# Clustered attention with two feed-forward stages: the softmax division moved from VectorE to ScalarE and GpSimd, and the order of some steps changed

## The diff under test

In the heads 0 to 13 VectorE no longer divides. ScalarE copies the undivided outputs from PSUM into `normal` (`copy_back`), after the copy of the cluster scores in step 4 and after the probabilities' copy in step 1, and GpSimd multiplies by the reciprocal of the sums where it used to copy. In the heads 14 and 15 VectorE still divides. `copy_key_onehots` is split in two: the first half stands ahead of the copies of the probabilities in step 1 (behind them in the first head), the second half behind the exponential of that step. TensorE makes the last product of the head before (`prob_values(h - 1, 5)`) ahead of the scores of step 0. In the first head the row maximum of the fourth tile stands ahead of the score maximum and best clusters of head 1, and the labels and one-hots of head 1 stand behind the first low halves of the probabilities; TensorE transposes these one-hots one step later. The loads of the first expert's chunks 1, 2 and 3 are started in heads 2, 5 and 8 ahead of the operands' splits, and no longer behind head 2 and behind the last pieces of the splits in heads 3 and 5.

```diff
--- before.py
+++ after.py
@@ -78,6 +78,7 @@
 PIECES = 4
 PIECES_AT = (2, 4, 8, 10)
 CHUNK_AT = (3, 4, 7, 9)
+HIGH_AT = (2, 5, 8)
 
 
 def build(nc, q, k, v, centroids, w_gate, w_ogate, w1, w2, w_in, w_out, out):
@@ -423,9 +424,6 @@
                                           weights[:, 0, 0, at].bitcast(F32), ALU.subtract)
                 if j == PIECES - 1:
                     last.then_inc(w_ready, 1)
-                    if c + 2 < CPU:
-                        pool.wait_ge(w_ready, c + 1)
-                        load_hi(0, c + 2)
 
             def split_operands(h, b, u):
 
@@ -470,9 +468,12 @@
             def spread(h, g):
 
                 pool.wait_ge(norm_done, 2 * h + g + 1)
+                pool.wait_ge(rsum_done, 2 * h + 2)
                 c = slice(g * HALF, (g + 1) * HALF)
-                pool.tensor_copy(glog_h[:, c, h // H, h % H], normal[:, g, :, D:])
-                pool.tensor_copy(x_sb[:, c, h // H, h % H * D:(h % H + 1) * D], normal[:, g, :, 0:D])\
+                pool.tensor_tensor(glog_h[:, c, h // H, h % H], normal[:, g, :, D:],
+                                   rsum[:, 1, c].unsqueeze(2).broadcast_to([P, HALF, 2 * E]), ALU.mult)
+                pool.tensor_tensor(x_sb[:, c, h // H, h % H * D:(h % H + 1) * D], normal[:, g, :, 0:D],
+                                   rsum[:, 1, c].unsqueeze(2).broadcast_to([P, HALF, D]), ALU.mult)\
                     .then_inc(spread_done, 1)
 
 
@@ -488,6 +489,8 @@
                     place_gates(0, 0, True)
                 if h + 1 < BH:
                     place_gates(h + 1, 1 - u, h == 0)
+                if h in HIGH_AT:
+                    load_hi(0, HIGH_AT.index(h) + 1)
                 if h + 2 < BH:
                     split_operands(h + 2, 0, u)
                     split_operands(h + 2, 1, u)
@@ -511,8 +514,6 @@
             attend(1, 0, 1)
             for h in range(2, BH):
                 attend(h, h // 2, h % 2)
-                if h == 2:
-                    load_hi(0, 1)
 
             pool.wait_ge(token_split, 2)
             pool.wait_ge(r_step, R_SLOTS)
@@ -591,15 +592,16 @@
                 act.wait_ge(tr_done, 2 * h + b + 1)
                 act.activation(whole[:, b], x_bank[bank], ACT.Copy, scale=qscale[:, 0:1]).then_inc(whole_done, 1)
 
-            def copy_key_onehots(h, u):
-
-                act.wait_ge(oh_tr, h + 1)
-                act.wait_ge(k_low, 16 * (h + 1))
-                for j in range(2):
-                    t = B2 + HALF * j
-                    last = act.activation(qk_t[D:D + NC, u, t:t + HALF, :].rearrange("p t n -> p (t n)"),
-                                          x_ps[64 * j + 32:64 * j + 32 + NC, :], ACT.Copy, scale=-MASKED)
-                last.then_inc(oh_done, 1)
+            def copy_key_onehots(h, j, u):
+
+                if j == 0:
+                    act.wait_ge(oh_tr, h + 1)
+                    act.wait_ge(k_low, 16 * (h + 1))
+                t = B2 + HALF * j
+                last = act.activation(qk_t[D:D + NC, u, t:t + HALF, :].rearrange("p t n -> p (t n)"),
+                                      x_ps[64 * j + 32:64 * j + 32 + NC, :], ACT.Copy, scale=-MASKED)
+                if j == 1:
+                    last.then_inc(oh_done, 1)
 
             def copy_cluster_scores(h):
                 act.wait_ge(ct_done, h + 1)
@@ -613,6 +615,13 @@
                                bias=nmax[:, k:k + 1], accum_out=sums[:, u, c, 0:1])\
                     .then_inc(exp_done, 1)
 
+            def copy_back(n):
+
+                act.wait_ge(back_done, n + 1)
+                if n >= 2:
+                    act.wait_ge(spread_done, n - 1)
+                act.activation(normal[:, n % 2], back_ps, ACT.Copy).then_inc(norm_done, 1)
+
             def copy_outputs(n, steps, first):
 
                 act.wait_ge(pv_done, steps)
@@ -624,19 +633,27 @@
                 un = 1 - u
                 for s in range(QT):
                     n = QT * h + s
+                    if s == 1 and ahead >= 1 and not first:
+                        copy_key_onehots(h + 1, 0, un)
                     for t in range(2):
                         act.wait_ge(pt_done, 2 * n + t + 1)
                         if t == 0 and not (first and s < 2):
                             act.wait_ge(pv_done, n - 1)
                         act.activation(p_t[:, s % 2, 0, t], pt_ps[:, t], ACT.Copy).then_inc(pth_done, 1)
-                    if s == 1 and ahead >= 1:
-                        copy_key_onehots(h + 1, un)
+                    if s == 1 and first:
+                        copy_key_onehots(h + 1, 0, un)
+                    if s == 1 and 2 * h - 1 < SPREAD and not first:
+                        copy_back(2 * h - 1)
                     if s == 4 and ahead >= 2:
                         copy_cluster_scores(h + 2)
+                    if s == 4 and 2 * h < SPREAD:
+                        copy_back(2 * h)
                     if s < HALF:
                         expo(h, HALF + s, u)
                     elif ahead >= 1:
                         expo(h + 1, s - HALF, un)
+                    if s == 1 and ahead >= 1:
+                        copy_key_onehots(h + 1, 1, un)
                     if s == 0 and not first:
                         copy_outputs(2 * h - 1, n, False)
                     if s == 3:
@@ -653,7 +670,8 @@
             copy_cluster_scores(0)
             for b in range(2):
                 first_high(1, b, FIRST_BANKS[1][b])
-            copy_key_onehots(0, 0)
+            for j in range(2):
+                copy_key_onehots(0, j, 0)
             expo(0, 0, 0)
             expo(0, 1, 0)
             copy_cluster_scores(1)
@@ -917,25 +935,21 @@
 
             def reciprocals(h, u):
                 dve.wait_ge(exp_done, QT * (h + 1))
+                if h:
+                    dve.wait_ge(spread_done, min(2 * h, SPREAD))
                 dve.tensor_reduce(rsum[:, 0, :], sums[:, u], AX.X, ALU.add).then_inc(rsum_done, 1)
                 dve.wait_ge(rsum_done, 2 * h + 1)
                 dve.reciprocal(rsum[:, 1, :], rsum[:, 0, :]).then_inc(rsum_done, 1)
                 dve.wait_ge(rsum_done, 2 * h + 2)
 
-            def normalise(h, g, direct, early_group, rows=back_ps):
-
+            def normalise(h, g, rows=back_ps):
 
                 n = 2 * h + g
                 dve.wait_ge(back_done, n + 1)
                 c = slice(g * HALF, (g + 1) * HALF)
-                if direct:
-                    parts = [(glog_h[:].rearrange("p c b h e -> p c (b h e)")[:, c, 2 * E * h:2 * E * (h + 1)],
-                              slice(D, BACK)),
-                             (x_sb[:, c, h // H, h % H * D:(h % H + 1) * D], slice(0, D))]
-                else:
-                    if not early_group:
-                        dve.wait_ge(spread_done, n - 1)
-                    parts = [(normal[:, g], slice(0, BACK))]
+                parts = [(glog_h[:].rearrange("p c b h e -> p c (b h e)")[:, c, 2 * E * h:2 * E * (h + 1)],
+                          slice(D, BACK)),
+                         (x_sb[:, c, h // H, h % H * D:(h % H + 1) * D], slice(0, D))]
                 for dst, part in parts:
                     width = part.stop - part.start
                     last = dve.tensor_tensor(dst, rows[:, :, part],
@@ -963,8 +977,8 @@
                 for s in range(QT):
                     if s == 1 and ahead >= 1:
                         copy_query_onehots(h + 1, 1, un)
-                    if s == 1 and not first:
-                        normalise(h - 1, 1, ahead == 0, isinstance(h, int) and h < 2)
+                    if s == 1 and ahead == 0:
+                        normalise(h - 1, 1)
                     if s == 5 and ahead >= 2:
                         highest_score(h + 2)
                         best_clusters(h + 2)
@@ -975,11 +989,14 @@
                                           ALU.subtract).then_inc(ptl_done, 1)
                     if s == 3:
                         reciprocals(h, u)
-                    if s == 4:
-                        normalise(h, 0, ahead < 2, first, back_ps if ahead else last_back)
+                    if s == 4 and ahead < 2:
+                        normalise(h, 0, back_ps if ahead else last_back)
                     if s == 5 and ahead >= 2:
                         highest_label(h + 2)
                         one_hot(h + 2)
+                    if s == 0 and first:
+                        highest_label(1)
+                        one_hot(1)
                     if s < 2:
                         rowmax(h, 4 + s)
                     elif ahead >= 1:
@@ -1006,11 +1023,9 @@
                 copy_query_onehots(0, j, 0)
             for c in range(3):
                 rowmax(0, c, c)
+            rowmax(0, 3)
             highest_score(1)
             best_clusters(1)
-            rowmax(0, 3)
-            highest_label(1)
-            one_hot(1)
             attend(0, 0, True, 3)
             attend(1, 1, False, 3)
             for i in range(1, BH // 2 - 2):
```

(6 more changed lines are left out.)

## The computation

```python
# attention: 2 batches x 8 heads, 768 queries and keys, 64 wide, 16 clusters for each head
q_assign = argmax(q_n @ c_n.T); k_assign = argmax(k_n @ c_n.T)
scores = scale * q @ k.T
scores = where(q_assign == k_assign, scores, -1e9)
scores = scores - max(scores, axis=-1)
attn = exp(scores)
attn = attn / (sum(attn, axis=-1) + 1e-9)      # the division
x = attn @ v
# mixture of 8 experts, one for each of 1536 tokens: 512 -> 1024 -> 512, scaled by two gates
# feed-forward: 512 -> 2048 -> 512
```

## Where the time went without the edit

| what | value |
|---|---|
| median of three runs | 816.43 us |
| the profiled execution, its own time | 816.88 us |
| its span in the profile | 814.8 us |
| attention: first to last turning of outputs (L1386) | 33.7 to 283.5 us |
| PE busy, 60 to 84 us | 24.00 of 24.00 us |
| PEld, DVE, ACT, POOL busy, 60 to 84 us | 22.31, 21.49, 20.95, 15.58 us |
| PE, DVE, ACT busy, 12 to 24 us | 10.69, 8.15, 7.21 of 12.00 us |
| PE, DVE, ACT busy, 24 to 36 us | 11.06, 10.94, 10.12 of 12.00 us |
| granted TensorE clock, 0 to 276 us | 1.00 |

### One profiled run, no edit

How to read it: one execution, slowest core, us unless ns; L and a number is a source line. 1 busy time by engine, 2 the same in 40 slices (tenths; PEclk the granted TensorE clock), 3 DMA queues, 4 the chain that set the end, 5 groups by cost and what they waited for, 6 DMA issues and landing times.

```text
span 814.8 us, 12685 instructions
## 1 busy us (share of the span) xinstructions
PE 787.0 (97%) x4282; PEld 667.6 (82%) x4283; DVE 450.0 (55%) x807; ACT 373.5 (46%) x726; POOL 328.7 (40%) x321
## 2 busy tenths in 40 slices
PE   7999999999999859999999999999999999999996
PEld 4899999999998637888888888888888888888885
DVE  6898888888998863122122122235455444554443
ACT  4888888887888544232232222212222322332222
POOL 2345654464542057598857766674000100010001
PEclk9999999999999959999999999999999999999998
DMA  7675767456524077789769769583000100010001
GB/s 159 154 198 138 159 166 181 91 105 164 112 60 107 10 258 280 233 310 336 270 225 345 244 229 347 206 291 99 1 1 1 51 1 1 0 52 1 1 0 52
DMA packets 69426, 114.87 MB, mean 141 GB/s; under 512 B 30272, under 2 KB 33856, under 8 KB 68352
## 3 DMA queue, kind: packets, MB, share of 16 engines
q1 hardware_dynamic: 53568, 70.17, 30.4%
q0 software_dynamic: 15808, 44.04, 16.1%
HBM read 92.37 MB, written 6.29 MB: 121 GB/s over the span
## 4 chain that ended last, share of the span: by engine, by line
PE 93%; ACT 3%; DVE 2%; DMA 1%; issue 0%; POOL 0%; POOLq 0%; SPq 0%; ACTq 0%
PE ps L1625 16%; PE ps L1579 16%; PE ps L1537 13%; PE ps L1557 13%; PE ps L1356 7%; PE ps L1374 4%; PE ps L1342 4%; PE ps L1343 4%; PE ps L1372 4%; PE ps L1386 3%; PE ps L1547 2%; PE ps L1304 1%; PE ps L1283 1%; PE ps L1314 1%; PE ps L1510 1%; PE ps L1274 1%
## 5 line engine op out<-in xcount | busy, mean ns | idle before, releaser
L412 POOL TENSOR_TENSOR weights<-raw_w,weights 128x2048 fp32r<-128x2048 f32 x34 | 157.3, 4631 | 50.9 <-DMA weights<-in_moe_w 36.9
L1625 PE MATMUL ps<-weights,g_t 128*128 128x512 f32 x576 | 141.0, 394 | 0.3 <-DVE g_t L1205 0.3
L1579 PE MATMUL ps<-y_t,weights 128*128 128x512 f32 x564 | 136.9, 391 | 0.0
L1625 PEld LDWEIGHTS ps<-weights,g_t 128*128 128x128 f32 x576 | 107.3, 188 | 24.7 <-DVE g_t L1177 0.8
L1579 PEld LDWEIGHTS ps<-y_t,weights 128*128 128x128 f32 x564 | 105.8, 188 | 23.6 <-POOL weights L412 0.2
L1537 PE MATMUL ps<-weights,x_t 128*128 x456 | 112.2, 402 | 1.1 <-ACT x_t L705 1.1
L1557 PE MATMUL ps<-weights,h_t 128*128 x456 | 109.3, 395 | 0.0
L974 DVE TENSOR_TENSOR p_t<-ps,p_t 128x384 fp32r<-128x384 f32 x192 | 97.7, 551 | 19.3 <-ACT p_t L631 17.4
L564 POOL DMA_INDIRECT out<-y_sb,order_u x12 | 11.7, 979 | 233.9 <-ACT y_sb L811 232.2
L1537 PEld LDWEIGHTS ps<-weights,x_t 128*128 128x128 f32 x456 | 85.8, 192 | 19.6 <-issue 1.6
L631 ACT ACTIVATE p_t<-ps 128x384 fp32r<-128x384 f32 x192 | 83.9, 489 | 38.0 <-PE ps L1356 36.3
(11 more groups left out here) (191 smaller groups left out, 1021.3 us busy)
## 6 DMA issues: line engine op xcount, KB each, us to landing
raw_w<-in_moe_w SPq DMA_DIRECT2D x32, 1024.0 KB, 6.8
weights<-in_moe_w POOLq DMA_DIRECT2D x28, 1024.0 KB, 9.4
qk_t<-qk_t SPq DMA_DIRECT2D x47, 192.0 KB, 3.2
qk_t<-qk_t SPq DMA_DIRECT2D x16, 384.0 KB, 4.0
raw_w<-in_moe_w_in SPq DMA_DIRECT2D x4, 1024.0 KB, 6.0
weights<-in_moe_w_in POOLq DMA_DIRECT2D x4, 1024.0 KB, 7.9
raw_w<-in_moe_w_out SPq DMA_DIRECT2D x4, 1024.0 KB, 8.1
weights<-in_moe_w_out POOLq DMA_DIRECT2D x4, 1024.0 KB, 12.6
```

Of the source, the lines that this page charges most:

```text
L412: pool.tensor_tensor(weights[:, unit % 2, 1, c * CHUNK:(c + 1) * CHUNK], low_chunk(unit, c), high_chunk(unit, c).bitcast(F32), ALU.subtrac ...
L1579: last = mm(ps[:, UP_BANKS[n % 2], :], wi[:, a, k, f * P:(f + 1) * P], y_ts[g % 2][:, b, k, :], start=(k == 0 and j == 0), stop=(k == KC - ...
L1625: last = mm(ps[:, t, :], g_t[:, n % 2, a, t * P:(t + 1) * P], wo[:, b, f, :], start=(f == 0 and j == 0), stop=(f == FC2 - 1 and j == 2))
```

## Measured

Change in run time: -0.52%.

The changed kernel takes 812.26 us, the median of six runs (811.74 to 812.89), against 816.43 us before, here also the median of six runs: a ratio of 0.9948 with a 95% interval of 0.9937 to 0.9958, 4.2 us faster. The profiled execution took 812.4 us, its span is 810.6 us.

The account below looks back on a forecast made before the run. TensorE was taken to bound the attention from 36 to 250 us, VectorE the first head. Gains of 2.4 us over 14 heads and 0.5 us, rounded to 3.1 with the last heads, gave 816.4 - 3.1 = 813.3 us, range 811.3 to 816.2.

Parts of the forecast that it names:

- The step on the division: VectorE's division in each half head: its 0.41 us were claimed to be off the path in themselves.
- The step on the two waits: Step 1: TensorE's weight loads wait only twice a head, 0.2 us each, 4.7 us in 13 heads; 0.17 us a head won.
- the wait ahead of the turning: Step 1, for ScalarE's copy of the outputs: this copy no longer waits, so the turning starts about 0.16 us earlier per head.
- the wait for the emptied bank: Step 1, ahead of the first product into bank 6: most of this 0.2 us wait was expected to stay.
- the bank's copy: ScalarE in step 1: the copy freeing bank 6 comes behind half the one-hots and two copies of probabilities.
- The step on the first head: First head: VectorE is the path, and reordering its work wins its 0.5 us of idle time before 27.83 us.
- The last heads: End of the attention: they round the summed gain of 2.9 us up to 3.1 us.
- The strongest way to slower: ScalarE becomes the path: one-hots and two copies delay exponentials 0.3 us in 14 heads, 4 us; 818 us; slower 0.09.

## Looking back

### Why the prediction held in its number and not in all of its steps

The forecast was 813.3 us, 811.3 to 816.2, and faster with a chance of 0.72; 812.26 us was measured, 4.2 us less than before. The sum had three terms: 0.17 us in each of 14 heads, 0.5 us in the first head, and 0.2 us in the last ones.

**The main cause.** Most of the gain lies in step 1 of each head, which went from 3.07 to 2.80 us; 0.09 us is given back in step 2, so a head went from 16.43 to 16.25 us. Heads 1 to 12 won 2.2 us of the 4.2 in this way, and the heads 13 to 15 another 0.6 us. Step 1 ends with TensorE's products into a PSUM bank that must have been emptied. Ahead of them stand, one behind the other, the last product of the head before, ScalarE's copy of the outputs, TensorE's turning of them, and the division. At the same time the row maximum, the one-hots, the division and the low halves of the probabilities (0.95, 1.14, 0.41 and 1.01 us) come one after another on VectorE. Both chains have to be shortened at once, and three parts of the change did that together: TensorE's new order, the division moved, and the copy of the key one-hots split in two. With TensorE's new order alone the kernel took 818.81 us, with the division moved alone 825.46 us, with these two together and the copy of the key one-hots left whole 826.09 us, all slower than the 816.75 us beside them; with everything but TensorE's order it took 818.37 us. TensorE's order with the split copy, but with the division left on VectorE, was not run; the split changes ScalarE's order only, and that VectorE would still come late there is argued from the first of these runs.

**The step on the division failed.** The prediction said that the 0.41 us of VectorE for each half head were off the path in themselves, since TensorE waited only twice in a head. They were not. Already in the kernel before, the division starts 1.78 us into step 1, 0.02 us behind the end of VectorE's one-hots; once TensorE's order removes the first wait, VectorE is what TensorE waits for. The new order puts the scores of step 0 behind a product that takes 0.78 us; the row maximum of these scores starts 0.12 us ahead of step 1 in place of 0.37 us, and with the division still on VectorE step 1 grew by those 0.25 us, to 3.32 us. With the division put ahead of the one-hots, still on VectorE, the product started early (2.03 us into the step), but the low halves came late (2.51 us into the step and not 2.11): TensorE waited 8.7 us for them in 13 heads, and the kernel took 819.08 us. So in both places that were tried on VectorE the division is on the path, and taking it away from there is no harmless extra.

**The step on the two waits was wrong in the second one, and luck made up for it.** The prediction let the wait ahead of the turning go (0.16 us a head) and said that most of the wait for the emptied bank would stay. In the changed kernel both are gone: from 36 to 250 us TensorE's weight loads wait 0.4 us once, where it was 4.7 us. Step 1 is 0.27 us shorter, 0.19 us of it ahead of the scores, through the turning, and the rest between the scores and the product into the bank. So the two waits of 0.36 us together were worth 0.27 us, and the second of them under 0.1 us. The 0.16 us were also read in a way that does not hold: they are 4.1 us of ScalarE's waits shared among 26 copies, but the wait lies in one of the two copies of a head, 0.32 us each time. The loss of 0.09 us in step 2 was not foreseen. 0.27 less 0.09 is 0.18 us (0.185 from the heads' own lengths), beside the 0.17 forecast. That the two agree so well is luck: a gain at the bank that the prediction denied met a loss that it did not see.

**What lost the 0.09 us in step 2.** It is the split of the key one-hots' copy. Step 2 lasts 2.48 and 2.49 us in the two kernels with the split (the whole change, and the whole change without TensorE's order) and 2.38 to 2.39 us with TensorE's order alone, with the division moved alone, with both of these and a whole copy, and with the first head's order alone. In the program the transposes of the next operands in step 2 wait for the copy's second half. In heads 7 to 9 of the changed kernel that half ends 0.50 us into step 2, the weights of these transposes are loaded at 0.62 us and the scores behind them start at 0.99 us; in the same heads of the kernel before and of the one with both parts and the whole copy, the copy has ended before step 2, and it is 0.55 and 0.90 us. The split kernels also share the new order of the weight loads, which was not run by itself.

**Why the bank's copy was not late.** The prediction put it behind half of the one-hots and two copies of probabilities and took that for a delay. But in part ScalarE would have idled there: in the kernel with TensorE's order, the moved division and the whole copy, the next probabilities' transposes are ready 0.25 us after the outputs' copy. Half of the one-hots, 0.48 us, fills that gap and delays the probabilities by the other 0.25 us; it ends at 122.80 us, and the probabilities follow at 122.82 us. The bank's copy starts at 123.57 us, 1.54 us into the step, where the VectorE division started 1.78 us into it, and that is early enough: the product starts 0.17 us behind the last product of the scores, as these follow one another. The whole copy, 0.97 us, in front of the bank costs more than all there is to win: with it step 1 lasts 3.73 us and not 2.80 us. In that kernel the first head's order and the loads' order were put back as well; the first head's order alone leaves step 1 at 3.07 us.

The Trainium skill, page "PSUM — Partial Sum Buffer", section "Engine vs sequencer instructions", says that the queues of ScalarE, VectorE and GpSimd are strictly first in, first out. The traces agree: with TensorE's order alone the turning ends 1.45 us into step 1, and the division waits behind VectorE's 1.14 us of one-hots until 2.03 us. The Trainium skill's page "GPSIMD Engine Reference", section "Specifications", gives "None" for GpSimd's access to PSUM; in the changed kernel its two multiplications (0.27 and 0.51 us) read ScalarE's copy in SBUF, and no run here has it read the bank.

**The step on the first head was right and a little small.** The forecast took 0.5 us, the time for which VectorE idled ahead of the score maximum with the fourth tile's scores nearly ready. The first head lasts 17.32 us before, 16.75 us in the changed kernel and 16.72 us with the first head's order alone, so that order makes all of the gain of 0.6 us. With it alone a lead of 0.5 us lasted to head 13; that kernel took 815.58 us, 0.9984 of the one before (0.9971 to 0.9998).

**The last heads were sized about right, and what came behind the attention was in no term.** From the start of head 13 to the last turning of outputs the lead grows by 0.58 us; the forecast had 0.54 us there, two of its 14 heads and the 0.2 us. In all the attention won 3.43 us, where the sum had 3.1. A further 0.77 us come behind the attention, in code that the change leaves alone. From the start of the last turning of outputs to the end of the span it is 531.8 us before and 531.1 after, and 530.5 to 532.4 us in the six kernels with parts of the change, so 0.8 us is within what this part does by itself. About 0.2 us of it lie where the TensorE clock rises, between the first expert's twelfth and thirteenth product (below); the cause of the rest stays open.

**The strongest way to slower named the right engine and another path.** The prediction let the one-hots and the two copies ahead of the exponentials delay these by 0.3 us in each of 14 heads, and gave 818 us; its own terms, 4 us less the 0.5 us of the start, give 819.9 us. The exponentials were not what held TensorE: with everything but TensorE's order they start 2.21 us into step 1, earlier than the 2.48 us of most heads before, and still the kernel took 818.37 us. What came late on ScalarE was the copy that empties the bank, 1.96 us into the step there and 2.48 us with the division moved alone (825.46 us), and TensorE's product waited for it. The chance of 0.09 for slower was right for the bundle only because its parts fit each other; of the bundle's parts for step 1, alone or in the pairs that were run, none was faster.

The new order of the weight loads was not tried by itself, so its share is not known; the steps 0 and 3 to 5, in which no other part of the change saves time, have the same length to 0.01 us with it and without.

### What to carry to other kernels

Where two short waits stand behind each other in one loop step, follow the chain that ends at the last one through every engine's own order before giving either a price: removing the first may only show the next engine's queue, here 0.25 us more and not 0.2 us less. When a task moves to another engine, ask what stands ahead of it there; with the whole one-hots' copy of 0.97 us in front of it, and not half of it, each head was 0.84 us longer (17.09 against 16.25 us). And ask which idle gap of the new engine can take the deferrable work, and who waits for the part that is put off: the split copy cost nothing in step 1 and 0.09 us in step 2.

### What the runs showed of the hardware

The granted TensorE clock is 0.50 on the mean from 285 to 300 us both before and after, a stretch in which TensorE is busy 4.8 and 6.9 of 15 us, waiting for the routing and the gathered rows. The first 12 products of the first expert take 5.48 us in both kernels, at the lower of the two levels (1.2 GHz), where the next 12 take about 3.0 us at 2.4 GHz. Ten microseconds of each kernel's profile (PE, PEld, DVE, ACT and POOL busy, granted clock, DMA share, GB/s), first before, then after:

```profile
300.00:310.00 10.00, 9.63 (x49) 7.53 (x48) 7.55 (x18) 4.55 (x6) 8.17 (x8) 0.76 1.02 362
```

```profile
300.00:310.00 10.00, 9.63 (x57) 7.61 (x57) 6.73 (x7) 7.08 (x8) 9.09 (x5) 0.96 0.80 289
```

Most of the difference between 0.76 and 0.96 is that the changed kernel is 3.6 us further on. The rows of single microseconds put the rise at 304.8 us before (0.60 from 304 to 305 us) and at 300.7 us after (0.63 from 300 to 301 us), which is 5.9 and 5.4 us behind the first product. With the first head's order alone it comes at 301.9 us (0.55 from 301 to 302 us), 3.6 us behind the first product, and the first 12 products took 4.69 us. So the clock does not rise at one place of the work, and the moment at which it does can add or take some tenths of a microsecond that no edit explains.
